# A fused attention and two-layer network on one core: the beginning put in another order

## The chip, the cores and the metric

The kernel runs on one core of a Trainium2 chip. The metric is the device time of one execution in microseconds (us), as a median over runs. Engines are named as the profile names them: PE is TensorE (PEld its weight loads), DVE is VectorE, ACT is ScalarE, POOL is GpSimd, SP is the engine that issues most DMAs.

## What is computed

The reference, cut to what matters (8 batches, 8 heads, 576 tokens, head dimension 64; the layers are 512 to 2048 to 512 over 4608 tokens):

```python
k_p = k.reshape(B, H, Sp, 8, D).mean(axis=3)        # 72 pooled keys
v_p = v.reshape(B, H, Sp, 8, D).mean(axis=3)
scores = scale * np.matmul(q, k_p.transpose(0, 1, 3, 2))
attn = softmax(scores)
x = np.matmul(attn, v_p)                            # -> 4608 tokens x 512
h = x @ moe_w_in
g = np.where(h >= 1, h, np.where(h <= -1, 0.0, (h + 1) ** 2 / 4))
x = g @ moe_w_out
h = x @ moe2_w_in
out = (h / (1 + np.exp(-h))) @ moe2_w_out
```

Everything is fp32.

## The kernel before, in words

**Matmuls of the layers.** Each fp32 product is three passes (lines 742 to 745): both operands are split into a high part in the short fp32 format and a rest ("hi" and "lo"), and hi·hi, hi·lo and lo·hi are summed in PSUM. ACT makes the high part of a weight piece (`split_high`, line 900), POOL or DVE the rest (`split_low`, lines 1352 and 1126). A piece is 128x512; loads are numbered n = 0, 1, 2, ... in the order in which they are used, n = 0 to 3 being the first quarter of the first layer's weights, 4 to 7 its second quarter, 8 onwards (up to 11) pieces of the second.

**Blocks.** 4608 tokens are nine blocks of 512. For each block and layer there are 16 steps: `hidden(B, s)` (12 matmuls of 512 columns), a gate on DVE, ACT and POOL (clamp, square, maximum, high part, rest), and `output(B, s)` (12 matmuls). While a block of layer one runs, the attention of the next batch is computed in slots between its steps: K turns pooled keys, S makes scores, Q turns queries, V multiplies by the pooled values. The tables `FIRST` (block 0, line 41) and `STEADY` (the rest) say which piece of attention stands in which slot. From the end of the beginning on, PE's queue is full.

**The beginning** (PE lines 860 to 889, ACT 1083 to 1113, DVE 1295 to 1339, POOL 1388 to 1403) makes the attention of the first 512 tokens before any block can start. It goes over four pairs of heads, c = 0 to 3, called first to fourth pair here:

1. the pair's keys are pooled (eight rows to one): pairs 0 and 1 by DVE with one reduction (line 1300), pairs 2 and 3 by POOL in three halving adds (`pool_early`, line 376). The values of all four pairs are pooled by POOL, its queue being k2, v0, k3, v1, rest of load 0, v2, rest of load 1, v3, rests of loads 2 to 9;
2. PE transposes keys and queries (`first_keys`, `first_queries`), ACT copies both out of PSUM (lines 1064 and 1069);
3. PE makes the scores (`first_scores`, line 831; 8 matmuls of 144 columns with their weights, line 674) in the banks of `early_s[c]`: ps_y for pairs 0, 2 and 3, ps_h for pair 1;
4. DVE takes the maximum and subtracts it (`first_take`, lines 1140 and 1142), ACT takes the exponential (line 929), DVE sums, inverts and multiplies (`first_normalise`, lines 1148 to 1157);
5. PE transposes the probabilities into ps_a (`first_probs`, line 702), ACT copies them (line 1077), PE multiplies by the values (`first_values`, line 708), ACT makes the high part of the block's input (line 1081) and DVE the rest (`first_input`, line 1211);
6. `first_hidden(c, ...)` are the matmuls of steps 0 to 3 for a quarter of the depth each; they fill PE between the later pairs and then follow without gaps.

Engines work through their queues in the order written; a wait on a semaphore holds everything behind it. Because pair 2's scores reuse ps_y's banks, `first_scores(2)` waits for `prob_made` 1, and pair 3's for `prob_made` 3.

After the beginning, DVE pools the keys of the second batch with two reductions of 72x2048 (`pool_second_keys`, line 1303: `kv_raw` and `second_k`, signals `kv_added` 3 and 6). K for that batch stands in slot 0, ahead of `hidden(0, 4)` and in front of S of unit 0, and waits for `kv_added` 6. The first gates (`first_gates`, ACT line 1013, DVE line 1255) follow behind DVE's two reductions; on ACT the high parts of loads 8 and 9 stand before the gates.

Of the kernel before, what the change touches and what calls it, by code (L numbers as in the profile page):

```python
# [8 lines left out]
ACT = mybir.ActivationFunctionType  # L9
AXIS_X = mybir.AxisListType.X  # L10

P = 128
BLOCK = 512
POOL = 8
PAIRS = 4
# [15 lines left out]
UNITS = 5  # L31
# [6 lines left out]

FIRST = {0: [("K", 0)], 27: [("K", UNITS)]}
for _u in range(UNITS + 1):
    FIRST.setdefault(4 * _u, []).append(("S", _u))
    FIRST.setdefault(4 * _u + 3, []).append(("Q", _u))
# [30 lines left out]

FIRST_HIGH = {1: (10,), 3: (11, 12), 4: (13, 14), 5: (15, 16), 6: (17, 18), 7: (19, 20), 8: (21, 22),
              9: (23, 24), 10: (25, 26), 11: (27, 28), 12: (29, 30), 13: (31,)}
FIRST_LOW_POOL = {2: (11,), 3: (12,), 4: (13,), 5: (15,), 6: (17, 18), 7: (20,), 8: (22,), 9: (24,),
                  10: (26,), 11: (28,), 12: (30,)}
FIRST_LOW_DVE = {4: (10,), 5: (14,), 6: (16,), 7: (19,), 8: (21,), 9: (23,), 10: (25,), 11: (27,), 12: (29,),  # L80
                 13: (31,)}
FIRST_BEGINS = {6: (20, 21, 22, 23), 7: (24, 25, 26), 9: (27, 28), 11: (29, 30), 12: (31,)}
FIRST_POOLING = {3: ((0, 0),), 4: ((0, 1),), 6: ((0, 2),), 8: ((1, 0),), 9: ((1, 1), (1, 2)),
# [9 lines left out]
def build(nc, q, k, v, w_in1, w_out1, w_in2, w_out2, x_dram, y_dram, out):  # L93
# [12 lines left out]
    with ExitStack() as ctx:  # L106
# [91 lines left out]
        first_bank = [ps_h[:, 0, :], ps_h[:, 1, :], ps_y[:, 2, :], ps_y[:, 3, :]]  # L198
        early_kT = [ps_y[:, 2, c * keys:(c + 1) * keys] for c in range(PAIRS)]
        early_qT = ps_y[:, 3, :]  # L200
        early_s = [ps_y, ps_h, ps_y, ps_y]
        early_o = [ps_h[:, 0, :], ps_h[:, 1, :], ps_h[:, 0, :], ps_y[:, 0, :]]


# [85 lines left out]
        ORDER = [0, 1, 2, 3, 8, 9, 10, 11, 4, 5, 6, 7, 12, 13, 16, 17, 18, 19, 14, 15, 20, 21,  # L290
                 24, 25, 26, 27, 22, 23, 28, 29, 30, 31]
        PLACE = [ORDER.index(i) for i in range(W_PIECES)]
        POOL_LOADS = list(range(10)) + [n for loads in FIRST_LOW_POOL.values() for n in loads]

        def w_piece(i):
            quarter, r = divmod(i, KC + 4)
# [358 lines left out]
        def _(pe):  # L655
# [43 lines left out]
            def turn_pair_probs(rows):  # L699
                for r in range(2):  # L700
                    for t in range(TILES):
                        last = nc.tensor.transpose(ps_a[0:keys, r, t * P:(t + 1) * P],  # L702
                                                   rows[:, 2 * t + r, 0:keys], ident[:])
                last.then_inc(pT_made, 1)

# [111 lines left out]

            def first_keys(c):  # L820
                pe.wait_ge(early_added[2 * c], 3)
                transpose_keys(early_kT[c], c).then_inc(kT_made, 1)

            def first_queries(c):
                pe.wait_ge(early_q_landed[c], 32)
                for t in range(TILES):
                    cols = slice(t * P, (t + 1) * P)
                    last = nc.tensor.transpose(early_qT[:, cols], early_q[c][:, cols], ident[:])
                last.then_inc(qT_made, 1)

            def first_scores(c):
                pe.wait_ge(qT_copied, c + 1)
                pe.wait_ge(kT_copied, 2 * c + 2)
                if c >= 2:
                    pe.wait_ge(prob_made, 2 * c - 3)
                pair_scores(early_s[c], c)

            def first_probs(c):
                pe.wait_ge(prob_made, c + 1)
                turn_pair_probs(prob_of[c % 2])  # L840
# [17 lines left out]
                        last.then_inc(h_done, 1)  # L858

            pe.wait_ge(ident_made, 1)  # L860

            for i in range(20):
                nc.tensor.transpose(first_bank[i % 2][:, 0:P], ident[:], ident[:])
            for c in range(2):
                first_keys(c)
                first_queries(c)
                first_scores(c)
            first_keys(2)
            first_queries(2)
            first_probs(0)  # L870
            first_scores(2)
            first_values(0)
            first_probs(1)
            first_keys(3)
            first_queries(3)
            first_values(1)
            first_scores(3)
            first_probs(2)
            first_hidden(0, (2, 3))
            first_values(2)  # L880
# [18 lines left out]
        def _(act):  # L899
# [107 lines left out]
            def split_and_load(s):  # L1007
                for n in FIRST_HIGH.get(s, ()):
                    split_high(n)
                for n in FIRST_BEGINS.get(s, ()):  # L1010
                    load_weight(act, n)

            def first_gates():
                gate_begin(0, 0, 0)
                gate_begin(0, 1, 0)
                gate_high(0, 0)
                gate_high(0, 1)
                split_and_load(1)
                gate_begin(0, 2, 0)
                gate_begin(0, 3, 0)  # L1020
                gate_high(0, 2)
                split_and_load(3)
                attention_slot(0, 0, UNITS)
                gate_begin(0, 4, 0)
                attention_slot(0, 1, UNITS)
                gate_high(0, 3)
                split_and_load(4)
                gate_begin(0, 5, 0)
                gate_high(0, 4)
                attention_slot(0, 4, UNITS)  # L1030
                split_and_load(5)
                gate_high(0, 5)
# [38 lines left out]
            def first_exp(c):  # L1071
                act.wait_ge(scores_taken, c + 1)
                exp_rows(scores_in(early_s[c]))

            def first_probs(c):
                act.wait_ge(pT_made, c + 1)
                nc.scalar.activation(pT_early, ps_a[0:keys, :, :], ACT.Copy).then_inc(pT_copied, 1)

            def first_input(c):
                act.wait_ge(o_made, c + 1)  # L1080
                nc.scalar.activation(x_hi[:, c, :], early_o[c], ACT.Copy).then_inc(x_hi_done, 1)
# [7 lines left out]
            first_queries(2)  # L1089
            first_exp(1)  # L1090
            first_probs(0)
            first_input(0)
            first_exp(2)
            first_probs(1)
            first_keys(3)
            first_queries(3)
            split_high(0)
            first_input(1)
            first_probs(2)
            first_exp(3)  # L1100
            split_high(1)
            first_input(2)
            split_high(2)
            split_high(3)
# [3 lines left out]
            first_input(3)  # L1108
            split_high(6)
            split_high(7)  # L1110
            split_high(8)
            split_high(9)
            first_gates()
            one_block(0, 0, UNITS, start=AHEAD + 2)
            with act.Fori(1, batches - 1) as b:
# [9 lines left out]
        def _(dve):  # L1125
# [129 lines left out]
            def first_gates():  # L1255
                for s in (0, 2):
                    gate_begin(0, s)
                    gate_begin(0, s + 1)
                    gate_end(0, s, 0)
                    gate_end(0, s + 1, 0)  # L1260
                attention_slot(0, 0, UNITS)
                gate_begin(0, 4)
                split_some(4)
                attention_slot(0, 3, UNITS)
                gate_end(0, 4, 0)
                attention_slot(0, 1, UNITS)
                gate_begin(0, 5)
                gate_end(0, 5, 0)
                attention_slot(0, 4, UNITS)
                split_some(5)  # L1270
                attention_slot(0, 5, UNITS)

            def split_some(s):
                for n in FIRST_LOW_DVE.get(s, ()):
                    split_low(n)
# [20 lines left out]
            nc.vector.memset(prob[:, :, keys:PAD], 0.0).then_inc(pad_zero, 1)  # L1296
            dve.wait_ge(pad_zero, 1)
            for c in range(2):
                dve.wait_ge(early_landed[2 * c], 16)
                pool_at_once(nc.vector, early_kv[2 * c], k_sum[:, 2 * c:2 * c + 2, :]  # L1300
                             ).then_inc(early_added[2 * c], 3)

            def pool_second_keys(half):

                if half == 0:
                    dve.wait_ge(kv_landed, 16)
                else:
                    dve.wait_ge(second_k_landed, 16)
                dve.wait_ge(kT_made, 2 * half + 2)
                pool_at_once(nc.vector, (kv_raw, second_k)[half], k_sum[:, 4 * half:4 * half + 4, :]  # L1310
                             ).then_inc(kv_added, 3)

            def first_take(c):
                if c >= 1:
# [10 lines left out]
            first_normalise(0)  # L1325
            first_normalise(1)
            first_take(2)
            first_input(0)
            first_normalise(2)
            first_input(1)  # L1330
            first_take(3)
            first_normalise(3)
            dve.wait_ge(q_tail_landed, 128)
            nc.vector.transpose(qT[:, 0:PAIRS * TAIL], q_tail[:]).then_inc(q_turned, 1)
            first_input(2)
            pool_second_keys(0)
            first_input(3)
            pool_second_keys(1)
            first_gates()
            one_block(0, 0, UNITS, start=AHEAD + 2)  # L1340
            with dve.Fori(1, batches - 1) as b:
# [9 lines left out]
        def _(pool):  # L1351
# [13 lines left out]
            def gate_low(B, s):  # L1365
# [2 lines left out]
                                        g_hi[:, s % G_BUFS, :].bitcast(F32), ALU.subtract  # L1368
                                        ).then_inc(g_lo_done, 1)

            def first_block():
                for s in range(FC):
                    gate_low(0, s)
                    for n in FIRST_LOW_POOL.get(s, ()):
                        split_low(n)
                    for load, stage in FIRST_POOLING.get(s, ()):
                        pool_half(pool, 0, load, stage)
# [20 lines left out]
            pool_early(pool, 2, 1)  # L1398
            split_low(1)
            pool_early(pool, 3, 1)  # L1400
            for n in range(2, 10):
                split_low(n)
            first_block()
            with pool.Fori(1, batches - 1) as b:
                one_block(b, True)
# [28 lines left out]
```

## Time and profile before

| | |
|---|---|
| median of 3 runs | 1679.81 us (1677.75 to 1681.06) |
| the profiled execution, its own time | 1679.0 us |
| its span, first to last instruction | 1677.2 us |
| PE busy | 1665.1 us (99% of the span) |
| DVE, ACT, POOL busy | 652.0, 507.5, 539.0 us |
| mean granted TensorE clock | 0.999 |

A row of a timeline gives the start and the length in us, the engine, the line, the operation, out<-in with partitions x elements, how many instructions it merges, and in brackets the engine's idle time before it and what ended it. Neighbouring instructions of a pipelined engine overlap by some tenths in these rows, so the step from one to the next is a little under the length shown. For the matmuls of 128 partitions the step is 0.23 us at 512 columns.

### The profile page before, as it was taken

Reading aid. Unit: us, or ns where it says so; the run is one execution under the profiler, and the core shown is the slowest. Engines: PE = TensorE matmul, PEld = TensorE weight load, DVE = VectorE, ACT = ScalarE, POOL = GpSimd, SP = SyncE. Lnnn points to the kernel's source line nnn. Section 1 sums busy time; section 2 is a strip of 40 time slices with the busy share of each in tenths; the row PEclk is TensorE's granted clock in tenths of the full one; section 3 lists DMA queues with packets and bytes.
Section 4 is the critical chain, followed back from the end, with each engine's and each line's share of the span. In section 5 each row is a group of like instructions: output and inputs, shape, how many; then the busy total and the mean of one; then the engine's idle time right before and its main releaser. Section 6 shows DMA issues by size and latency. Waiting matters only on the chain.

```text
span 1677.2 us, 21129 instructions
## 1 busy us (share of the span) xinstructions
PE 1665.1 (99%) x7592; PEld 1357.1 (81%) x7592; DVE 652.0 (39%) x901; ACT 507.5 (30%) x858; POOL 539.0 (32%) x418
## 2 busy tenths in 40 slices
PE   7999999999999999999999999999999999999999
PEld 6878787877878787788888888888888888888887
DVE  7875555555555555522464221212121212121211
ACT  4443232323223232322344222223222322222222
POOL 6664434343442434322222222222222222222222
PEclk9999999999999999999999999999999999999999
DMA  8664434344343434310233010101010101010000
GB/s 220 163 164 105 104 109 95 101 99 109 95 109 104 93 101 98 109 58 1 70 125 95 13 51 1 50 0 50 0 50 0 50 0 50 0 50 0 25 0 25
DMA packets 141463, 114.99 MB, mean 69 GB/s; under 512 B 86676, under 2 KB 98068, under 8 KB 141428
## 3 DMA queue, kind: packets, MB, share of 16 engines
q1 hardware_dynamic: 139700, 111.38, 24.1%
q10 hardware_dynamic: 1728, 3.15, 0.6%
q8 instruction: 21, 0.34, 0.1%
q14 instruction: 14, 0.11, 0.0%
HBM read 74.65 MB, written 39.85 MB: 68 GB/s over the span
## 4 chain that ended last, share of the span: by engine, by line
PE 98%; DVE 1%; DMA 1%; ACT 0%; issue 0%; SPq 0%; DVEq 0%; ACTq 0%
PE ps_y L743 16%; PE ps_y L744 16%; PE ps_y L745 16%; PE ps_h L743 15%; PE ps_h L745 15%; PE ps_h L744 15%; PE ps_a L674 2%; PE ps_h L708 1%; DMA early_k<-in_k_dram 0%; PE ps_a L695 0%; PE ps_h L729 0%; PE ps_a L708 0%; PE ps_a L702 0%; DMA y_dram<-y_sb 0%; PE ps_y L674 0%; PE ps_a L659 0%
## 5 line engine op out<-in xcount | busy, mean ns | idle before, releaser
L1367 POOL TENSOR_TENSOR g_lo<-g_tmp,g_hi 128x512 fp32r<-128x512 f32 x286 | 370.4, 1295 | 995.1 <-ACT g_hi L991 995.1
L743 PE MATMUL ps_h<-x_hi,win_hi 128*128 128x512 f32 x1144 | 445.9, 390 | 0.2 <-DVE g_tmp L1237 0.2
L744 PE MATMUL ps_h<-x_lo,win_hi 128*128 128x512 f32 x1144 | 445.1, 389 | 0.0
L745 PE MATMUL ps_h<-x_hi,win_lo 128*128 128x512 f32 x1144 | 445.1, 389 | 0.0
L1237 DVE TENSOR_TENSOR g_tmp<-g_tmp,ps_h 128x512 f32<-128x512 f32 x144 | 99.0, 688 | 579.7 <-ACT g_tmp L981 579.7
L743 PEld LDWEIGHTS ps_h<-x_hi,win_hi 128*128 128x128 f32 x1144 | 214.6, 188 | 46.9 <-issue 1.2
L745 PEld LDWEIGHTS ps_h<-x_hi,win_lo 128*128 128x128 f32 x1144 | 214.8, 188 | 44.7
L744 PEld LDWEIGHTS ps_h<-x_lo,win_hi 128*128 128x128 f32 x1144 | 214.8, 188 | 44.5
L991 ACT ACTIVATE g_hi<-g_tmp 128x512 fp32r<-128x512 f32 x286 | 180.3, 630 | 188.1 <-DVE g_tmp L1237 102.9
L743 PE MATMUL ps_y<-g_hi,wout_hi 128*128 128x512 f32 x576 | 228.6, 397 | 0.0
L744 PE MATMUL ps_y<-g_lo,wout_hi 128*128 128x512 f32 x576 | 224.6, 390 | 0.0
L745 PE MATMUL ps_y<-g_hi,wout_lo 128*128 128x512 f32 x576 | 224.2, 389 | 0.0
L743 PE MATMUL ps_y<-wout_hi,g_hi 128*128 128x512 f32 x576 | 224.1, 389 | 0.0
L744 PE MATMUL ps_y<-wout_lo,g_hi 128*128 128x512 f32 x576 | 224.1, 389 | 0.0
L745 PE MATMUL ps_y<-wout_hi,g_lo 128*128 128x512 f32 x576 | 224.1, 389 | 0.0
L984 ACT ACTIVATE g_tmp<-g_tmp 128x512 f32<-128x512 f32 x142 | 89.7, 632 | 416.1 <-DVE g_tmp L1226 416.1
L981 ACT ACTIVATE g_tmp<-ps_h 128x512 f32<-128x512 f32 x144 | 86.1, 598 | 421.6 <-PE ps_h L745 421.6
L1226 DVE TENSOR_SCALAR g_tmp<-ps_h 128x512 f32<-128x512 f32 x142 | 97.0, 684 | 225.3 <-PE ps_h L745 223.2
L743 PEld LDWEIGHTS ps_y<-g_hi,wout_hi 128*128 128x128 f32 x576 | 108.1, 188 | 44.7 <-issue 22.7
L373 POOL TENSOR_TENSOR kv_raw<-kv_raw 72x1024 f32<-72x1024 f32 (+1 forms) x56 | 103.0, 1839 | 115.7 <-DMA kv_raw<-in_k_dram 75.6
L1233 DVE SCALAR_TENSOR_TENSOR g_tmp<-g_tmp,ps_h 128x512 f32<-128x512 f32 x142 | 97.5, 687 | 76.0 <-ACT g_tmp L984 73.6
L745 PEld LDWEIGHTS ps_y<-g_hi,wout_lo 128*128 128x128 f32 x576 | 108.1, 188 | 23.1
(130 smaller groups left out, 1216.2 us busy)
## 6 DMA issues: line engine op xcount, KB each, us to landing
p_dram<-w_raw SPq DMA_DIRECT2D x24, 384.0 KB, 2.3
x_raw<-y_dram SPq DMA_DIRECT2D x18, 512.0 KB, 4.5
kv_raw<-in_k_dram SPq DMA_DIRECT2D x15, 576.0 KB
kv_raw<-in_v_dram SPq DMA_DIRECT2D x15, 576.0 KB
x_raw<-x_dram SPq DMA_DIRECT2D x16, 512.0 KB, 4.5
out_dram<-y_sb SPq DMA_DIRECT2D x32, 256.0 KB, 2.1
q_pair<-in_q_dram SPq DMA_DIRECT2D x120, 64.0 KB, 4.9
pT<-p_dram SPq DMA_DIRECT2D x56, 128.0 KB
```

What stands on the lines that cost most here:

```text
L373: return eng.tensor_tensor(dst if stage == 2 else raw[:, :, 0:width], raw[:, :, 0:width], raw[:, :, width:2 * width], ALU.add)
L674: last = mm(banks[:, t // 2, at:at + 2 * keys], qT[:, t * P:(t + 1) * P], kT[:, c, :, :].rearrange("p r k -> p (r k)"), start=True, stop=True)
L743: mm(dst, w_h, a_h, start=first, stop=False)
L744: mm(dst, w_h, a_l, start=False, stop=False)
L745: return mm(dst, w_l, a_h, start=False, stop=last)
L981: nc.scalar.activation(t, ps_h[:, s % 2, :], ACT.Sigmoid).then_inc(sigmoid_done, 1)
L984: nc.scalar.activation(t, t, ACT.Square, bias=1.0).then_inc(square_done, 1)
L991: nc.scalar.activation(g_hi[:, s % G_BUFS, :], t, ACT.Copy).then_inc(g_hi_done, 1)
L1226: nc.vector.tensor_scalar(t, bank_of(B, s), -1.0, 1.0, ALU.max, ALU.min).then_inc(ramp_done, 1)
L1233: nc.vector.scalar_tensor_tensor(out=t, in0=t, scalar=0.25, in1=h, op0=ALU.mult, op1=ALU.max).then_inc(g_done, 1)
L1237: nc.vector.tensor_tensor(t, t, h, ALU.mult).then_inc(g_done, 1)
L1367: nc.gpsimd.tensor_tensor(g_lo[:, s % G_BUFS, :], gate_place(B, s), g_hi[:, s % G_BUFS, :].bitcast(F32), ALU.subtract).then_inc(g_lo_done, 1)
```

## The change

- PE: `first_scores(2)` moves from behind `first_probs(0)` to ahead of it, into ps_a, where pair 3's scores go too; the transposed probabilities move from ps_a to two banks of ps_y; pair 2's scores no longer wait for `prob_made` 1. Keys and queries of pair 3 come ahead of the first values, and pair 3's scores ahead of `first_values(1)`. 14 transposes of `ident` whose results nobody reads are added, 8 ahead of pair 2's scores and 6 behind them; the 20 at the very start all go to one bank.
- DVE: the keys of pairs 0 and 1 are pooled in three halving adds instead of one reduction; `first_normalise(2)` goes ahead of `first_input(0)`, `first_take(3)` ahead of `first_input(1)`; the turn of the last 64 tokens' queries goes to the end; only the first half of the second batch's keys stays, so that the gates follow at once; the rest of load 9 comes to DVE, that of load 10 goes to POOL.
- POOL: the second half of the second batch's keys (`second_k`), in three adds, between the rests of loads 7 and 8.
- K of the second batch moves from slot 0 to slot 1, behind `hidden(0, 4)`.
- ACT: the exponential of pair 2 and the high part of load 0 go ahead of the first input; the high parts of loads 8 and 9 go in between the first gates.

```diff
-FIRST = {0: [("K", 0)], 27: [("K", UNITS)]}
+FIRST = {1: [("K", 0)], 27: [("K", UNITS)]}
-FIRST_LOW_POOL = {2: (11,), ...
+FIRST_LOW_POOL = {1: (10,), 2: (11,), ...
-FIRST_LOW_DVE = {4: (10,), 5: (14,), ...
+FIRST_LOW_DVE = {5: (14,), ...
-        early_s = [ps_y, ps_h, ps_y, ps_y]
+        early_s = [ps_y, ps_h, ps_a, ps_a]
+        early_p = ps_y[0:keys, 0:2, :]
             def first_scores(c):
...
-                if c >= 2:
-                    pe.wait_ge(prob_made, 2 * c - 3)
+                if c == 3:
+                    pe.wait_ge(prob_made, 3)
@@ TensorE
-            for i in range(20):
-                nc.tensor.transpose(first_bank[i % 2][:, 0:P], ident[:], ident[:])
+            warm(20, first_bank[0][:, 0:P])
...
             first_queries(2)
+            warm(8, ps_a[:, 0, 0:P])
+            first_scores(2)
+            warm(6, early_qT[:, 0:P])
             first_probs(0)
-            first_scores(2)
+            first_keys(3)
+            first_queries(3)
             first_values(0)
             first_probs(1)
-            first_keys(3)
-            first_queries(3)
+            first_scores(3)
             first_values(1)
-            first_scores(3)
             first_probs(2)
@@ ScalarE
             first_probs(0)
+            first_exp(2)
+            split_high(0)
             first_input(0)
-            first_exp(2)
-            first_probs(1)
             first_keys(3)
             first_queries(3)
-            split_high(0)
+            first_probs(1)
+            split_high(1)
             first_input(1)
+            first_exp(3)
             first_probs(2)
-            first_exp(3)
-            split_high(1)
...
-            split_high(8)
-            split_high(9)
@@ ScalarE, first_gates
+                gate_begin(0, 2, 0)
+                split_high(8)
+                gate_begin(0, 3, 0)
+                split_high(9)
+                gate_high(0, 2)
                 split_and_load(1)
-                gate_begin(0, 2, 0)
-                gate_begin(0, 3, 0)
-                gate_high(0, 2)
@@ VectorE
-                dve.wait_ge(early_landed[2 * c], 16)
-                pool_at_once(nc.vector, early_kv[2 * c], ...)
+                pool_early(dve, c, 0)
...
             first_take(2)
+            first_normalise(2)
             first_input(0)
-            first_normalise(2)
+            first_take(3)
             first_input(1)
-            first_take(3)
             first_normalise(3)
+            first_input(2)
+            pool_second_keys()
+            first_input(3)
             dve.wait_ge(q_tail_landed, 128)
             nc.vector.transpose(qT[:, 0:PAIRS * TAIL], q_tail[:]).then_inc(q_turned, 1)
-            first_input(2)
-            pool_second_keys(0)
-            first_input(3)
-            pool_second_keys(1)
@@ VectorE, first_gates
+                split_low(9)
                 gate_begin(0, 4)
-                split_some(4)
                 attention_slot(0, 3, UNITS)
+                attention_slot(0, 1, UNITS)
                 gate_end(0, 4, 0)
-                attention_slot(0, 1, UNITS)
@@ GpSimd
+            def pool_second_keys():
+                pool.wait_ge(second_k_landed, 16)
+                pool.wait_ge(kT_made, PAIRS)
+                for stage in range(3):
+                    pool.wait_ge(kv_added, 3 + stage)
+                    pool_stage(nc.gpsimd, second_k, stage, k_sum[:, 4:8, :]).then_inc(kv_added, 1)
...
-            for n in range(2, 10):
-                split_low(n)
+            split_low(2)
...
+            split_low(7)
+            pool_second_keys()
+            split_low(8)
```

## Rows read from the trace of the kernel before

**Rows 1.** The page: busy time, and the chain that ended last by engine.

```profile
PE 1665.1 (99%) x7592; PEld 1357.1 (81%) x7592; DVE 652.0 (39%) x901; ACT 507.5 (30%) x858; POOL 539.0 (32%) x418
PE 98%; DVE 1%; DMA 1%; ACT 0%; issue 0%; SPq 0%; DVEq 0%; ACTq 0%
```

**Rows 2.** Stretches: start:end, length, busy us of each engine, PEclk, DMA.

```profile
30.00:42.00 12.00, 12.00 (x63) 9.07 (x63) 11.65 (x10) 7.65 (x14) 11.84 (x11) 1.00 0.79 201
...
15.90:17.90 2.00, 1.96 (x10) 1.76 (x11) 1.80 (x4) 0.01 (x1) 1.84 (x4) 0.52 1.06 288
```

**Rows 3.** Timeline of PE in the beginning and at slots 0 and 8.

```profile
1.54 4.43 PE L863 MATMUL ps_h<-ident 128*128 128x128 f32 x20 [1.54 <-POOL ident L1390]
...
12.93 0.60 PE L828 MATMUL ps_y<-ident,early_q 128*128 128x128 f32 x4
15.94 1.92 PE L702 MATMUL ps_a<-ident,prob 128*72 128x128 f32 x8 [2.41 <-DVE prob L1157]
17.65 2.01 PE L674 MATMUL ps_y<-kT,qT 128*128 128x144 f32 x8
...
24.25 1.22 PE L674 MATMUL ps_y<-kT,qT 128*128 128x144 f32 x8 [0.20 <-DVE prob L1157]
25.30 1.04 PE L702 MATMUL ps_a<-ident,prob 128*72 128x128 f32 x8
...
28.45 1.08 PE L708 MATMUL ps_h<-pT,v_sum 72*64 72x512 f32 x4 [0.72 <-issue]
...
41.24 0.42 PE L659 MATMUL ps_a<-ident,k_sum 72*128 72x72 f32 x4
...
65.99 1.24 PE L674 MATMUL ps_a<-kT,qT 128*128 128x144 f32 x8
```

**Rows 4.** Timeline of DVE in the first 66 us.

```profile
7.64 1.90 DVE L388 TENSOR_REDUCE k_sum<-early_k 72x128 f32<-72x1024 f32 x1 [1.25 <-DMA early_k<-in_k_dram]
...
17.05 0.76 DVE L1157 TENSOR_TENSOR g_tmp<-ps_h,row_inv 128x576 f32<-128x576 f32 x1
19.76 0.76 DVE L1140 TENSOR_REDUCE row_max<-ps_y 128x8 f32<-128x576 f32 x1 [1.96 <-PE ps_y L674]
...
35.65 3.89 DVE L388 TENSOR_REDUCE k_sum<-second_k 72x256 f32<-72x2048 f32 x1
...
46.56 0.68 DVE L1132 TENSOR_TENSOR wout_lo<-w_early,wout_hi 128x512 fp32r<-128x512 f32 x1
...
49.24 0.46 DVE L1157 TENSOR_TENSOR prob<-prob,row_inv 128x288 f32<-128x288 f32 x1
...
55.93 2.28 DVE L1132 TENSOR_TENSOR win_lo<-w_early,win_hi 128x512 fp32r<-128x512 f32 x1
...
58.91 2.98 DVE L1151 TENSOR_SCALAR row_sum<-row_sum 128x8 f32<-128x8 f32 x1
...
65.23 0.69 DVE L1176 STREAM_TRANSPOSE qT<-q_pair 128x512 f32<-128x512 f32 x1
```

**Rows 5.** Timeline of ACT: queries of pair 2, probabilities of pair 2.

```profile
13.62 0.60 ACT L1069 ACTIVATE qT<-ps_y 128x512 f32<-128x512 f32 x1
...
26.38 1.02 ACT L1077 ACTIVATE pT<-ps_a 72x1024 f32<-72x1024 f32 x1 [1.48 <-PE ps_a L702]
```

**Rows 6.** Timeline of POOL: pooled keys and values, rests of loads.

```profile
10.16 2.06 POOL L373 TENSOR_TENSOR early_k<-early_k 72x512 f32<-72x512 f32 x2 [8.68 <-DMA early_k<-in_k_dram]
...
24.49 1.28 POOL L1358 TENSOR_TENSOR win_lo<-w_raw,win_hi 128x512 fp32r<-128x512 f32 x1 [4.10 <-ACT win_hi L918]
...
27.90 0.46 POOL L373 TENSOR_TENSOR v_sum<-early_v 72x128 f32<-72x128 f32 x1
```

**Rows 7.** Groups of POOL's adds by shape over the whole span: busy us, mean ns.

```profile
L373 POOL TENSOR_TENSOR kv_raw<-kv_raw 72x1024 f32<-72x1024 f32 x28 | 66.9, 2390 | 114.3 <-DMA kv_raw<-in_k_dram 75.6 <-DMA kv_raw<-in_v_dram 38.7
L373 POOL TENSOR_TENSOR kv_raw<-kv_raw 72x512 f32<-72x512 f32 x28 | 36.1, 1288 | 1.4
...
L373 POOL TENSOR_TENSOR k_sum<-kv_raw 72x256 f32<-72x256 f32 x14 | 10.3, 737 | 0.2
```

More of the change, by code:

```diff
@@ L77 @@
               9: (23, 24), 10: (25, 26), 11: (27, 28), 12: (29, 30), 13: (31,)}
-FIRST_LOW_POOL = {2: (11,), 3: (12,), 4: (13,), 5: (15,), 6: (17, 18), 7: (20,), 8: (22,), 9: (24,),
+FIRST_LOW_POOL = {1: (10,), 2: (11,), 3: (12,), 4: (13,), 5: (15,), 6: (17, 18), 7: (20,), 8: (22,), 9: (24,),
                   10: (26,), 11: (28,), 12: (30,)}
-FIRST_LOW_DVE = {4: (10,), 5: (14,), 6: (16,), 7: (19,), 8: (21,), 9: (23,), 10: (25,), 11: (27,), 12: (29,),
+FIRST_LOW_DVE = {5: (14,), 6: (16,), 7: (19,), 8: (21,), 9: (23,), 10: (25,), 11: (27,), 12: (29,),
                  13: (31,)}
@@ L292, in build @@
         PLACE = [ORDER.index(i) for i in range(W_PIECES)]
-        POOL_LOADS = list(range(10)) + [n for loads in FIRST_LOW_POOL.values() for n in loads]
+        POOL_LOADS = list(range(9)) + [n for loads in FIRST_LOW_POOL.values() for n in loads]
         def w_piece(i):
@@ L701, in turn_pair_probs @@
                     for t in range(TILES):
-                        last = nc.tensor.transpose(ps_a[0:keys, r, t * P:(t + 1) * P],
+                        last = nc.tensor.transpose(early_p[:, r, t * P:(t + 1) * P],
                                                    rows[:, 2 * t + r, 0:keys], ident[:])
@@ L816, in first_block, with warm @@
                     attention_slot(0, s + 13, UNITS)
+            def warm(n, place):
+                for _ in range(n):
+                    nc.tensor.transpose(place, ident[:], ident[:])
             def first_keys(c):
@@ L1076, in first_probs @@
                 act.wait_ge(pT_made, c + 1)
-                nc.scalar.activation(pT_early, ps_a[0:keys, :, :], ACT.Copy).then_inc(pT_copied, 1)
+                nc.scalar.activation(pT_early, early_p, ACT.Copy).then_inc(pT_copied, 1)
             def first_input(c):
@@ L1298, in _ @@
             for c in range(2):
-                dve.wait_ge(early_landed[2 * c], 16)
[L1300 to L1311, printed above, removed]
+                pool_early(dve, c, 0)
+            def pool_second_keys():
+                dve.wait_ge(kv_landed, 16)
+                dve.wait_ge(kT_made, 2)
+                pool_at_once(nc.vector, kv_raw, k_sum[:, 0:4, :]).then_inc(kv_added, 3)
             def first_take(c):
@@ L1369, in gate_low, with pool_second_keys @@
                                         ).then_inc(g_lo_done, 1)
+            def pool_second_keys():
+                pool.wait_ge(second_k_landed, 16)
[3 more added lines that the diff above has]
+                    pool_stage(nc.gpsimd, second_k, stage, k_sum[:, 4:8, :]).then_inc(kv_added, 1)
             def first_block():
@@ L1400, in _ @@
             pool_early(pool, 3, 1)
-            for n in range(2, 10):
-                split_low(n)
+            split_low(2)
+            split_low(3)
+            split_low(4)
+            split_low(5)
+            split_low(6)
+            split_low(7)
+            pool_second_keys()
+            split_low(8)
             first_block()
```

## The prediction, as it was made before the changed kernel was seen

> **What bounds the kernel now.** The page first: PE is busy 1665.1 us of 1677.2 and makes up 98% of the chain that ended last [rows 1], so only time in which PE stands still, or runs at its lower clock, can be won: 12.1 us of idle time in all. By stretches, PE is busy without a gap from 30 us on (12.00 of 12.00) [rows 2]; nearly all that can be won lies ahead of that, and from 30 us on the order counts only where it could open a gap. In the timeline of PE the beginning shows three losses [rows 3]. The probabilities of pair 0 come after 2.41 us without work. They and pair 2's scores then run at a granted clock of 0.52 of full in 15.9 to 17.9 [rows 2], that is at 1.2 GHz and not at 2.4: 1.92 and 2.01 us, where the same work later takes 1.04 and 1.22 [rows 3]. And the third values start only at 28.45 [rows 3].
>
> What the reader should follow is DVE. It finishes pair 1 at 17.81 and stands idle 1.96 us until pair 2's scores come at 19.76 [rows 4]. From there the chain is pair 2's take, exponential and normalising, pair 3's scores at 24.25 [rows 3], copy of pair 2's probabilities on ACT at 26.38 [rows 5], values. The values at 28.45 also needed v2 from POOL, ready at 27.90 + 0.46 = 28.36 [rows 6]; both must come earlier.
>
> **The parts, one by one.**
>
> *Keys in steps.* One reduction took 1.90 us [rows 4]. The adds are of 512, 256 and 128 elements. A two-input DVE operation took 0.68 us at 512 and 0.46 at 288 [rows 4], so about 0.15 + 1.04 ns per element (the 576 row, 0.76, fits): 0.68, 0.43, 0.29, and two handovers of 0.04: 1.48, a gain of 0.41 us. Pair 1's keys landed for 7.64 in either case; its turn and scores, and DVE's end with pair 1, come 0.41 earlier: 17.40. Bounds: no gain, if 72 partitions of strided input cost more, and 0.5.
>
> In the trace a two-input DVE operation that ran beside POOL took 2.28 us, not 0.68 [rows 4]. POOL's first add stands at 10.16, where its keys landed [rows 6], and pair 1's adds end at 9.12, so none should meet. The Trainium skill (SBUF — State Buffer, "Who interferes with whom") says why one asks here: a VectorE operation with two SBUF inputs contends with a GpSimd one that reads SBUF, a reduction never does. The trace agrees on the first (2.28 against 0.68), and the rule speaks against this edit; had POOL started in time, the edit would lose and not gain.
>
> *The transposes.* Four transposes at 12.93 took 0.60 us [rows 3], with 0.27 for the last one a step of 0.11. The first 20 went at 4.43/20 = 0.22 [rows 3]. Having had work just before, the 14 should go at 0.11: 0.9 us from 13.42 on, then 0.7. Pair 2's queries are copied at 13.62 + 0.60 = 14.22 [rows 5], so the 8 delay the scores by 0.1: 14.31 to 15.55. The 6 end at 16.1, against prob 0 at 15.48 (15.89 less 0.41); probabilities of pair 0 run 16.1 to 17.1 at 2.4 GHz, now 15.94 to 17.86. At 0.22 each (upper bound) the scores end at 16.5, these at 18.8, and ACT's exponential behind their copy is 0.8 late.
>
> *Pair 2's scores early.* DVE takes them without a pause, at 17.31, not 19.76: **2.45 us** earlier. That is the main term. Taking ends at 18.87; ACT has copied pair 0's probabilities by 18.1 and makes the exponential 18.92 to 19.56; DVE, its input step now behind, normalises 19.62 to 21.62 (0.79 + 0.21 + 0.24 + 0.76). Before, this ended at 24.10.
>
> *Pair 3.* POOL has k3 at 17.84, as before. PE: keys and queries 17.9 to 18.6, values 0 until 19.5, probabilities of pair 1 until 20.4. ACT: high part of load 0 until 20.1, input 0 until 20.6, keys, then queries of pair 3 until 21.56. PE starts the scores at 21.68 for both reasons (24.25 before, 2.57 earlier). DVE takes them 23.0 to 24.55, ACT the exponential until 25.24, then copies pair 2's probabilities until 26.16. Values 2 start at 26.22, not 28.45 [rows 3]: **2.23 us** earlier. On POOL the rest of load 0 waited until 24.49 for ACT [rows 6]; now it starts at 20.4, so v2 is ready at 24.2, v3 at 28.0. PE's matmuls in between need x_lo 1 (22.2), x_lo 2 (25.2) and the rest of load 1 (25.4), all in time.
>
> *From values 2 to slot 0.* PE had no gap from here; its 12.79 us to the K at 41.24 [rows 3] stay, so its queue reaches slot 0 at 39.0. Needed on the way: probabilities of pair 3 at 27.3 (PE there at 28.0), their copy at 30.1 (PE at 31.05), the rests of loads 2 and 3 at 31.0, x_lo 4 at 33.3 (PE at 36.3). DVE's first reduction of second keys, 3.9 us, lies at 28.6 to 32.5. SP waits for its `kv_added` 3 only behind DMA issues that end long after.
>
> *Second keys on POOL, K behind hidden(0, 4).* The reduction of 3.89 us at 35.65 [rows 4] goes; POOL's rests of loads 4 to 7 follow ACT at 31.0 to 36.0, then the adds: 2.39 + 1.29 + 0.74 = 4.4 us [rows 7], until 40.4. PE reaches K at 39.0 + 0.65 (scores of unit 0) + 12 x 0.23 = 42.4: 2.0 us of slack. Slot 0 would have made it wait 1.4. ACT's high parts over second_k (load 10 on) wait for the same signal and come at 43.
>
> *Gates at once.* They cost nothing and win nothing on PE by themselves. DVE starts them with the first bank ready at 37.1; gate 0 is done at 39.2, `hidden(0, 4)` needs it at 39.7; POOL's rest of load 8 ends at 42.9, of gate 0 at 44.2, `output(0, 0)` is at 45.6. Half a us is the smallest slack. The rest of load 9 on DVE may be held by POOL (bounds 0.68 and 2.28, end at 46.0 at the latest) and is needed at 48.4. Behind it stand gate 4 and unit 0's probabilities, whose users are over 2 us off.
>
> **Sum**: 0.41 (inside the 2.45), 2.45 carried as 2.23 to PE's gapless stretch, nothing after: 2.2 us. The profiled execution would be 1679.0 - 2.2 = 1676.8, its span 1675.0; the median of before is 0.8 above its profiled execution, so 1679.81 - 2.2 = **1677.6 us**, 0.13% less. A measurement of this kernel can tell about 0.2% (3.4 us) from no change; the three runs of before span that much themselves.
>
> **Rivals.**
>
> *POOL holds DVE (slower).* Place: unit 1's pass behind slot 4. A DVE operation of 8 elements took 2.98 us beside POOL [rows 4], one of 512 elements 2.28. The queries for slot 8 were turned at 65.23 + 0.69 = 65.92, and PE took them at 65.99 [rows 3]: no slack. The whole train must move by 2.2 us; DVE follows the scores of slot 4, so it should. But POOL now has 4.4 us more to do and no pause at 48, and if DVE meets one more operation like that, slot 8 waits 2.8 us and the kernel takes 1679.81 - 2.2 + 2.8 = 1680.4. It decides once DVE's pass gets over 2.2 us longer than now. For it: zero slack. Against: the pass holds 5.2 us of such waits already, more than POOL's phase need give.
>
> *POOL's chain is late at K.* If the adds end after 42.4, each us there is lost: 1 us late gives 1678.6, 2.2 late no change. For it: POOL has ten operations in a row and DMA landings behind them; against: 2.0 us slack.
>
> *The clock falls anyway.* PE still has pauses near 0.9 us around 12 us and 21 us. At half rate pair 0's probabilities take 1.9 us; their copy ends at 19.0, DVE is not held, ACT's queries of pair 3 are 0.3 late: 1677.9. In the trace the clock fell behind 2.41 idle us; no pause here is that long. The Trainium skill (TensorE: Matmul & The Clock Gate, "HAM oscillation — how this bites in real kernels") says that TensorE is throttled again when idle; the trace agrees. By that rule the transposes are the cure, but by my sum they are worth only 0.3 us, since DVE is the chain there.
>
> *More than summed.* If ACT's handovers are shorter and PE's 0.7 us pause ahead of values 2 vanishes otherwise too, 3 to 3.5 us: 1676.5.
>
> *Nothing that can be told*: the beginning is 2% of the time and the gain is as small as the scatter; this is inside the forecast.
>
> **Chances.** Forecast as summed 0.62; clock 0.08; late at K, still within 0.2%, 0.08; POOL holds DVE 0.10; more than summed 0.12. With about 1 us of scatter on each median: faster by over 0.2% 0.18, within 0.2% 0.76, slower by over 0.2% 0.06. The range runs from the fifth case with scatter, 1675.4, to the slower rival's 1680.4.
>
> **What would show it.** PE's row of 2.41 us idle gone and the probabilities of pair 0 near 1.04 us; DVE's L1140 of pair 2 at about 17.3 with no idle time ahead; three adds of 0.68, 0.43, 0.29; values 2 near 26.2; the K rows near 42.4 without a wait; PE at slot 8's scores near 63.8. Wrong: a PE wait on POOL k_sum, on DVE qT, or a granted clock of 0.5 past 12 us.

## The result, and the profile after

22 runs of the changed kernel stand beside 22 of the kernel before: 1676.44 us median (1675.79 to 1683.96) against 1680.42 (1677.69 to 1683.53). The ratio of the two is 0.9983, with a 95% interval of 0.9977 to 0.9988: 2.9 us less, between 2.0 and 3.9. That is clear of noise and, by the ratio itself, under the 0.2% that the prediction set as its bound; the end of the interval lies a little over it. The two plain medians stand 4.0 us apart and the means 3.1, so the size of the gain is known to about 1 us and no better. The profiled execution took 1677.96 us (span 1676.2), only 1.0 us less than the one before.

The page's busy line and its chain by engine (as in [rows 1]):

```profile
PE 1664.5 (99%) x7606; PEld 1356.6 (81%) x7606; DVE 651.6 (39%) x904; ACT 507.8 (30%) x858; POOL 543.6 (32%) x421
PE 98%; DVE 1%; POOL 0%; DMA 0%; SPq 0%; issue 0%; ACT 0%; DVEq 0%
```

Stretches (start:end, length, busy us and instructions of each engine, PEclk, DMA share, GB/s; as in [rows 2]): one of the kernel before, then two of the changed kernel:

```profile
16.00:20.00 4.00, 4.00 (x18) 3.42 (x20) 1.94 (x5) 1.02 (x1) 3.69 (x6) 0.58 1.07 287
```

```profile
12.60:16.00 3.40, 3.04 (x26) 2.94 (x27) 3.23 (x8) 1.59 (x4) 3.24 (x5) 1.00 1.00 237
16.00:20.00 4.00, 3.14 (x23) 1.90 (x22) 3.13 (x6) 2.35 (x4) 3.76 (x5) 1.00 1.07 242
```

PE's timeline (as in [rows 3]):

```profile
13.51 1.04 PE L825 MATMUL ps_a<-ident 128*128 128x128 f32 x8
14.43 1.25 PE L676 MATMUL ps_a<-kT,qT 128*128 128x144 f32 x8
15.51 0.82 PE L825 MATMUL ps_y<-ident 128*128 128x128 f32 x6
16.16 1.04 PE L704 MATMUL ps_y<-ident,prob 128*72 128x128 f32 x8
...
26.05 1.08 PE L710 MATMUL ps_h<-pT,v_sum 72*64 72x512 f32 x4
...
38.91 0.71 PE L697 MATMUL ps_a<-kT,qT 128*64 128x144 f32 x8
42.45 0.42 PE L661 MATMUL ps_a<-ident,k_sum 72*128 72x72 f32 x4
...
65.44 1.25 PE L676 MATMUL ps_a<-kT,qT 128*128 128x144 f32 x8 [1.63 <-DVE qT L1183]
```

DVE's timeline (as in [rows 4]):

```profile
7.20 1.15 DVE L375 TENSOR_TENSOR early_k<-early_k 72x512 f32<-72x512 f32 x2 [1.19 <-DMA early_k<-in_k_dram]
8.38 0.29 DVE L375 TENSOR_TENSOR k_sum<-early_k 72x128 f32<-72x128 f32 x1
...
16.87 0.75 DVE L1147 TENSOR_REDUCE row_max<-ps_a 128x8 f32<-128x576 f32 x1
...
53.59 6.60 DVE L1139 TENSOR_TENSOR win_lo<-w_early,win_hi 128x512 fp32r<-128x512 f32 x1
...
64.69 0.69 DVE L1183 STREAM_TRANSPOSE qT<-q_pair 128x512 f32<-128x512 f32 x1
```

And POOL's, with the second keys (as in [rows 6, 7]):

```profile
35.86 3.79 POOL L375 TENSOR_TENSOR second_k<-second_k 72x1024 f32<-72x1024 f32 x2
39.72 0.74 POOL L375 TENSOR_TENSOR k_sum<-second_k 72x256 f32<-72x256 f32 x1
```

The clock is full from 12.6 on, the probabilities of pair 0 take 1.04 us (1.92 before), DVE takes pair 2 at 16.87 with no idle time (19.76 before), values 2 start at 26.05 (28.45), and PE reaches slot 0 at 38.91. Before, slot 0 began with K at 41.24, so it is reached 2.33 us earlier. K comes at 42.45 and waits for nothing. So far PE's rows are the predicted ones to 0.2 us, and DVE's take of pair 2 is 0.44 earlier than forecast. Then DVE's rest of load 14 is held 6.60 us beside POOL, the queries of slot 8 are ready only at 65.38, and PE waits 1.63 us: 2.33 - 1.63 = 0.7 of the 1.0 us between the spans. The profile shows an execution in which the slower rival took place in part.

How often? The runs have no trace, but each has its mean granted clock. Number and median time by clock, for the 100 executions of before that ran beside the experiments (one at 9220 us left out) and for the 33 of the changed kernel (22 and the 11 of e5):

```
mean clock      1.000          0.999          0.998          0.997          0.996
before, 100     23: 1678.85    42: 1678.54    13: 1679.53    14: 1680.93    8: 1681.51
changed, 33     26: 1676.20     6: 1677.97     1: 1683.96    -              -
```

Before is at 0.998 or lower in 35 of 100 executions, with a median of 1680.83, against 1679.12 of all 100; the changed kernel is in 1 of 33. The profile of before (0.999) was one of its better executions. But the clock is not all: the 23 executions of before at 1.000 are no faster than the 42 at 0.999, and some of them take 1683 us. No trace shows what those lost.

### The profile page after: what moved, and what is told of

The parts are those of the page before. It is cut to its first block, busy times and chain, and to the rows that moved or that the text cites. A ratio compares the mean times of both kernels' runs of the same rounds, so it can differ in the third digit from the quotient of the medians.

```text
span 1676.2 us, 21162 instructions
## 1 busy us (share of the span) xinstructions
PE 1664.5 (99%) x7606; PEld 1356.6 (81%) x7606; DVE 651.6 (39%) x904; ACT 507.8 (30%) x858; POOL 543.6 (32%) x421
## 4 chain that ended last, share of the span: by engine, by line
PE 98%; DVE 1%; POOL 0%; DMA 0%; SPq 0%; issue 0%; ACT 0%; DVEq 0%
PE ps_y L745 16%; PE ps_y L746 16%; PE ps_y L747 16%; PE ps_h L745 15%; PE ps_h L747 15%; PE ps_h L746 15%; PE ps_a L676 2%; PE ps_h L710 2%; DMA early_k<-in_k_dram 0%; DVE win_lo L1139 0%; PE ps_a L697 0%; PE ps_h L731 0%; PE ps_a L710 0%; POOL early_k L375 0%; PE ps_a L661 0%
```

## The experiments

Each kernel ran 11 or 12 times beside the kernel before, on one of three chips. The medians of before there were 1679.60 (e1 to e4), 1678.85 (e5 to e8), 1679.43 (e9 to e12). The changed kernel itself ran with e5 to e8 only. Where a loss against it is given for e1 to e4 or e9 to e12, it is a difference of medians from different chips, against 1676.44 and 1676.11. Ratios are to the kernel before, with 95% intervals.

### The changed kernel again (e5)

> The changed kernel itself, unchanged, on the same chip as the runs it is compared with here. Theory 1 (the opening gives 2.3 us in every execution, the rest of the measured 2.9 us is clock falls that before has and this has not): ratio 0.998 to 0.9985, most executions at 1676 to 1677. Theory 2 (the first comparison was lucky): ratio 0.999.

1676.11 us, ratio 0.9988 (0.9979 to 0.9997); seven of 11 runs lie between 1675.88 and 1676.12. The ratio is at theory 2's figure, but this interval and the first (0.9977 to 0.9988) touch, and before was 1.6 us faster on this chip than in the first comparison. The two theories are not told apart: most executions lie at 1676, as theory 1 has it. What is steady is the changed kernel, with medians of 1676.11 and 1676.44. In the profile (span 1674.1) slot 0 is reached at 38.73, and the rest of load 14 is held only so long that nobody waits:

```profile
53.40 2.91 DVE L1139 TENSOR_TENSOR win_lo<-w_early,win_hi 128x512 fp32r<-128x512 f32 x1
...
60.84 0.69 DVE L1183 STREAM_TRANSPOSE qT<-q_pair 128x512 f32<-128x512 f32 x1
```

The queries are ready at 61.5, PE comes at 63.47. The spans of the two profiles of the same kernel differ by 2.1 us, 1.6 of it this hold.

### What keeps the clock: transposes out (e2), early scores out (e6), both out (e9)

```diff
# e2
-            warm(8, ps_a[:, 0, 0:P])
             first_scores(2)
-            warm(6, early_qT[:, 0:P])
# e6
-            warm(8, ps_a[:, 0, 0:P])
-            first_scores(2)
-            warm(6, early_qT[:, 0:P])
+            warm(14, ps_a[:, 0, 0:P])
             first_probs(0)
+            first_scores(2)
# e9: as e6, without warm(14, ...)
```

> The changed kernel without the 14 unread transposes. Theory 1, the prediction's: the clock falls to half for one stretch behind 13 us, pair 0's probabilities take 1.9 us and the queue reaches slot 0 about 0.3 us later; time 0.3 us over the changed kernel, ratio to before 0.9985. Theory 2 (the clock is why the median moved by more than the profiled execution's 1.0 us): granted clock under 1.00 for several us in the opening in many executions, time 1.5 to 3 us over the changed kernel and a wide spread, ratio to before 0.999 to 1.000.

> The changed kernel with pair 2's scores put back behind the probabilities of pair 0; all 14 transposes stay, ahead of both, and the banks stay as changed. Theory 1 (the early scores are the main term, through DVE's take of pair 2): DVE takes pair 2 1.2 to 1.5 us later than in the changed kernel (16.87), PE reaches slot 0 1.2 to 1.5 us later than 38.9, ratio to before 0.9990 to 0.9993. Theory 2 (what counts is that PE has work and keeps its clock; where it stands matters little): within 0.4 us of the changed kernel, ratio 0.9985 or less.

> The changed kernel with pair 2's scores put back behind the probabilities of pair 0 and without the 14 transposes. Theory 1 (early scores and transposes are two ways to the same end, keeping PE's clock behind 13 us; either alone gave all but 0.3 us): both gone, the clock is at half for about 3.4 us, probabilities and scores of pairs 0 and 2 take 1.9 and 2.0 us, slot 0 is reached 1.3 to 2 us later than 38.9, median 1.5 to 2 us over the changed kernel (1676.1 to 1676.4), most executions at a mean clock of 0.999. Theory 2 (they are not the same and were small each): at most 0.6 us over it.

e2: 1677.01 us, ratio 0.9987 (0.9979 to 0.9996); its profile (slot 0 at 39.23) is at full clock although PE is busy only 1.98 of 4 us in 12 to 16. So the fall of the clock in theory 1 did not come, and theory 2 is wrong. Slot 0 is reached 0.32 us after the first profile's 38.91, but there the keys of pair 2 had also come 0.32 earlier (PE's row at 12.96, here at 13.28): with the scores early, the profile shows no price for the missing transposes. e6: 1676.27 us, ratio 0.9991 (0.9982 to 1.0), seven of 11 runs between 1676.17 and 1676.28, 0.2 to 0.3 us above e5 on the same chip (medians, lowest). DVE takes pair 2 at 17.15, not 16.87, and slot 0 is reached at 39.05. Theory 1 for e6, a loss of 1.2 to 1.5 us, is wrong. e9: 1678.67 us, ratio 0.9997 (0.9988 to 1.0006): nearly all of the gain is gone, somewhat more than theory 1 had. 9 of its 11 runs lie above 1677.9, where 7 of the 33 of the changed kernel do. Its profile, one stretch and PE's timeline:

```profile
16.00:20.00 4.00, 4.00 (x20) 3.77 (x18) 1.81 (x5) 1.02 (x1) 3.69 (x6) 0.50 1.06 279
```

```profile
15.53 1.92 PE L704 MATMUL ps_y<-ident,prob 128*72 128x128 f32 x8 [2.21 <-DVE prob L1162]
17.24 2.13 PE L676 MATMUL ps_a<-kT,qT 128*128 128x144 f32 x8
19.16 0.33 PE L661 MATMUL ps_y<-ident,k_sum 72*128 72x72 f32 x1
20.27 1.53 PE L710 MATMUL ps_h<-pT,v_sum 72*64 72x512 f32 x4
...
41.36 0.71 PE L697 MATMUL ps_a<-kT,qT 128*64 128x144 f32 x8
```

After 2.21 us of waiting PE works at 1.2 GHz, everything on it takes 1.5 to 1.9 times as long, and slot 0 comes at 41.36, as late as before. (Another 0.9 us of this execution is a wait of PE on a gate between 800 and 1200 us, far from the edit.) Early scores and transposes are two covers of the same hole: with either in place the other is worth 0.2 to 0.9 us, which the runs hardly tell from nothing, with both gone 2.2 to 2.6 (against 1676.44 and 1676.11).

### The second keys and K (e7, e10)

```diff
# e7
-FIRST = {1: [("K", 0)], 27: [("K", UNITS)]}
+FIRST = {0: [("K", 0)], 27: [("K", UNITS)]}
# e10, on DVE, behind the turn of the last queries
+            pool_second_half()
             first_gates()
# e10, on POOL
-            pool_second_keys()
             split_low(8)
```

In e10 `pool_second_half` is the reduction of `second_k` as before.

> The changed kernel with K of the second batch back in slot 0, second keys still on POOL. Theory 1, the prediction's: PE comes to slot 0 at 38.9 and POOL's adds end at 40.4, so PE waits 1.4 to 1.5 us there, time 1.4 us over the changed kernel, ratio about 0.999. Theory 2 (the wait only takes the place of the one at slot 8 of the changed kernel's profile): a wait of 1.4 us at slot 0, no wait at slot 8, time within 0.3 us of the changed kernel.

> The changed kernel with the second half of the second keys back on DVE, as a reduction of 3.9 us between the turn of the last queries and the gates; K stays in slot 1. Theory 1 (moving it to POOL is what lets the gates follow in time once the opening is shorter): DVE starts gate 0 at about 37.6 instead of 37.0, or later where the last queries land late; hidden(0, 4) waits up to 1 us for gate 0; time 0.3 to 1 us over the changed kernel. Theory 2 (no user is that early): same time within 0.2 us.

e7: 1678.83 us, ratio 0.9996 (0.9986 to 1.0005). The longest waits of PE in its profile:

```profile
PE ps_y L661 <- POOL k_sum L375: 2.5, 2, 1.6
PE ps_a L661 <- POOL k_sum L375: 1.7, 1, 1.7
```

The second row is K in slot 0, predicted at 1.4. The runs lie 1.5 us (lowest against lowest) to 2.7 us (medians) over e5. In the profile (span 1676.5, 2.4 over e5's) 1.7 us is this wait, and 0.5 is that PE came to slot 0 later, at 39.24 for 38.73; there is no wait at slot 8. What made the medians differ by 1.0 us more than the wait has no row.

e10: 1678.75 us, ratio 1.0 (0.9991 to 1.0009), more than either theory had. Waits of PE and DVE's timeline:

```profile
PE ps_h L745 <- DVE g_tmp L1240: 1.7, 1, 1.7
...
PE ps_a L676 <- DVE qT L1183: 0.8, 1, 0.8
```

```profile
35.82 0.43 DVE L1343 STREAM_TRANSPOSE qT<-q_tail 128x256 f32<-128x256 f32 x1
37.91 3.82 DVE L390 TENSOR_REDUCE k_sum<-second_k 72x256 f32<-72x2048 f32 x1 [1.66 <-issue]
41.66 1.27 DVE L1233 TENSOR_SCALAR g_tmp<-ps_h 128x512 f32<-128x512 f32 x2
```

DVE stands 1.66 us ahead of the reduction, gate 0 starts only behind it, and `hidden(0, 4)` waits 1.7 us for it. This execution also lost clock between 11 and 18 us, after late keys, and slot 8 waited 0.8 us behind a rest of load 14 that was held 5.73 us. The 11 runs are the better measure, and they have the whole gain gone; 8 of them lie above 1677.9. e11 below, on the same chip, took 1676.44.

Why more than the up to 1 us of theory 1? It let the reduction start as soon as DVE was free. But the second keys land late: in e12's profile DVE waits for them too, and starts only at 34.78.

```profile
34.78 3.90 DVE L388 TENSOR_REDUCE k_sum<-second_k 72x256 f32<-72x2048 f32 x1 [0.90 <-DMA second_k<-in_k_dram]
```

From there gate 0 could start at 38.7, where e5 starts it at 36.80; less the half us of slack that the prediction found, that is an estimated wait of 1.4 us even in a good execution. The lowest runs differ by 1.2 (1677.09 against 1675.88). The move to POOL, which the prediction costed at nothing, is what lets the rest of the gain reach PE.

### From the other side: the kernel before with transposes (e3, e12)

```diff
# e3, in the kernel before
             first_queries(2)
+            for i in range(12):
+                nc.tensor.transpose(ps_a[:, 0, 0:P], ident[:], ident[:])
             first_probs(0)
# e12: as e3, and
-            dve.wait_ge(q_tail_landed, 128)
-            nc.vector.transpose(qT[:, 0:PAIRS * TAIL], q_tail[:]).then_inc(q_turned, 1)
             first_input(2)
...
             pool_second_keys(1)
+            dve.wait_ge(q_tail_landed, 128)
+            nc.vector.transpose(qT[:, 0:PAIRS * TAIL], q_tail[:]).then_inc(q_turned, 1)
             first_gates()
```

> The kernel before, with 12 unread transposes between the queries of pair 2 and the probabilities of pair 0, nothing else. Theory 1: the probabilities of pair 0 and pair 2's scores go at full clock (1.04 and 1.25 us, not 1.92 and 2.01), DVE takes pair 2's scores at about 18.1 and not 19.76, values 2 come 1 to 1.6 us earlier but need v2 from POOL, whose rest of load 0 waits for ACT: gain 1 to 1.6 us, ratio 0.9992. Theory 2 (the clock costs a typical execution of before more than its profile shows): gain 2 us or more and a narrower spread, ratio 0.9988 or less.

> The kernel before with 12 unread transposes ahead of the probabilities of pair 0 (as in e3) and the turn of the last 64 tokens' queries put behind both reductions of the second keys. Theory 1 (e3 lost its gain again to the late queries and then to the second keys on DVE): no PE wait on x_lo, waits of 0.5 to 1.5 us in sum at slot 0 and gate 0 stay; 0.5 to 1 us faster than e3's 1677.98, ratio 0.9985. Theory 2 (the rest of the loss is the second keys alone): as e3.

e3: 1677.98 us, ratio 0.9987 (0.9978 to 0.9996), or 1.6 us by the medians: the ratio speaks for theory 2, the medians for theory 1. In its profile the pair 0 probabilities take 1.07 us, pair 2 is taken at 17.93 (19.76 before), and values 2 come at 26.66, 1.8 us earlier than in the profile of before. But in that execution (1681.31 us, the slowest of 11) it was all given back between 30 and 48 us. Waits of PE, the row of DVE behind them, and a stretch:

```profile
PE ps_h L743 <- DVE g_tmp L1235: 1.0, 1, 1.0
PE ps_h L743 <- DVE x_lo L1213: 0.8, 1, 0.8
...
PE ps_a L659 <- DVE k_sum L388: 0.7, 1, 0.7
```

```profile
32.23 0.45 DVE L1336 STREAM_TRANSPOSE qT<-q_tail 128x256 f32<-128x256 f32 x1 [3.96 <-DMA q_tail<-in_q_dram]
```

```profile
44.00:48.00 4.00, 4.00 (x13) 3.16 (x12) 3.24 (x6) 3.77 (x8) 3.44 (x3) 0.64 0.76 212
```

The queries of the last 64 tokens landed at 32.2, DVE stood 3.96 us for them, and the third input and both reductions stood behind. The waits come to 2.5 us, and behind the last of them (0.96 us, until 43.48) PE also works at a mean clock of 0.64 from 44 to 48. e12, with that turn moved, took 1677.61 us, ratio 0.9991 (0.9981 to 1.0002): 0.4 us under e3 by the medians, within the scatter. In its profile slot 0 begins with K at 39.39, 1.85 us earlier than in before's, so that 12 transposes and one moved turn bring most of the 2.33 us of the whole change. There is no wait on x_lo; one of 0.7 us on gate 0 is left, since the reduction of `second_k` waited 0.90 us for its own DMA and ended at 38.68. Its four best runs are 1676.45 to 1676.67, and the best is 0.7 us over the changed kernel's best.

### The turn of the last queries (e11)

```diff
             first_normalise(3)
+            dve.wait_ge(q_tail_landed, 128)
+            nc.vector.transpose(qT[:, 0:PAIRS * TAIL], q_tail[:]).then_inc(q_turned, 1)
             first_input(2)
```

(and taken out ahead of `first_gates()`, in the changed kernel)

> The changed kernel with DVE's turn of the last 64 tokens' queries put back ahead of the third input. Theory 1 (the DMAs of these queries land late in some executions, at 32.2 in the profile of e3, and then hold the third input and all behind it; this is the part of the gain that the prediction costed at nothing): DVE idle up to 3 us on q_tail, PE waits on x_lo and on gates by 1 to 2 us in such executions, median 0.5 to 2 us over the changed kernel and a wider spread. Theory 2 (the landing is early nearly always): no change in the median, a few executions late.

1676.44 us, ratio 0.9989 (0.9977 to 1.0). DVE waits even in this good execution:

```profile
28.59 0.45 DVE L1335 STREAM_TRANSPOSE qT<-q_tail 128x256 f32<-128x256 f32 x1 [1.68 <-DMA q_tail<-in_q_dram]
```

but PE reaches slot 0 at 38.69 and waits for nothing there: with the second keys gone from DVE its queue still has 2.7 us to spare ahead of gate 0. Theory 2 holds for the median. Whether a landing at 32 us would hurt the changed order was not seen.

### POOL's hold on DVE at slot 8 (e1, e8, e4)

```diff
# e1 in the changed kernel, e4 in the kernel before
-FIRST_LOW_POOL = {... 5: (15,), ...
+FIRST_LOW_POOL = {... 5: (14, 15), ...
-FIRST_LOW_DVE = {... 5: (14,), 6: (16,), ...
+FIRST_LOW_DVE = {... 6: (16,), ...
# e8
-    FIRST.setdefault(4 * _u + 3, []).append(("Q", _u))
+    FIRST.setdefault(4 if _u == 1 else 4 * _u + 3, []).append(("Q", _u))
```

> The changed kernel, with the rest of load 14 moved from DVE (where it took 6.60 us beside POOL, and PE waited 1.63 us for the queries of slot 8) to POOL's step 5. Theory 1 (the opening gives 2.3 us in every execution, and POOL's hold on DVE takes some of it back in some executions): no PE wait at slot 8, queries turned before PE comes, profiled execution 1.6 us under the changed kernel's 1677.96, about 1676.3; the median moves less, to about 0.998 of before. Theory 2 (the hold only moves to DVE's next operation beside POOL, the 8-element one of unit 1): PE waits 0.5 to 1.6 us at slot 8 all the same.

> The changed kernel with the turn of the queries for slot 8 moved on DVE from slot 7 to slot 4, ahead of the operations that POOL holds. Theory 1 (the hold costs PE only through these queries): no PE wait at slot 8 however long DVE is held; no execution between 1677.5 and 1678 at full clock; median 0 to 0.5 us under the changed kernel. Theory 2 (something else behind the held operation is late too, gate 6 or the probabilities): PE waits elsewhere by 1 us or more, no gain.

> The kernel before, with the rest of load 14 moved from DVE to POOL's step 5, nothing else. Theory 1 (POOL's hold on DVE costs a typical execution of before 1 to 2 us at slot 8, which its profile with no wait did not show): ratio 0.9990 to 0.9995, a narrower spread. Theory 2 (before never loses anything there, its excess is the clock in the opening): ratio 1.0000, spread as before.

e1: 1677.38 us, ratio 0.9988 (0.9978 to 0.9998), no gain over the changed kernel. Theory 2 is half right: the hold moved, to another operation than the one it named, and PE did not wait at slot 8. The profiled execution took 1677.43 all the same, since its opening, which is that of the changed kernel, ran in part at half clock (see the last section) and reached slot 0 only at 40.02.

```profile
57.34 5.29 DVE L1164 TENSOR_TENSOR prob<-prob,row_inv 128x576 f32<-128x576 f32 x1
```

e4: 1678.51 us, ratio 0.9995 (0.9986 to 1.0003), with the same operation held 5.28 us; not told apart from no change. e8: 1676.79 us with one execution of 4782 us left out, ratio 0.9993 (0.9982 to 1.0004). Its profile has no wait at slot 8, but DVE's ops were held no longer than 2.26 us there, so the case that it was made for did not come up, and nothing was gained that the runs can show. The hold reached PE in two profiles (1.63 us in the changed kernel's first, 0.8 in e10's); how often it does is open.

No version here beats the changed kernel beyond the scatter.

## Why the prediction came out right, and where not

- **Size and sign.** 2.2 us forecast, 2.9 (2.0 to 3.9) measured; 1677.6 forecast, 1676.44 measured. That is the figure of the rival "more than summed" (1676.5), but not by its reasons: the opening gave 2.33 us at slot 0, not 3 to 3.5.
- **Keys in steps**: two adds in 1.15, the third 0.29, 1.47 in all for the predicted 1.48. They met no POOL operation (POOL's first is at 10.32). In this trace pair 1's keys also landed at 7.20, 0.4 earlier than in before's; that is scatter, since DVE starts on them between 7.10 and 7.64 in the profiles of e1, e2 and e5 to e8. So part of DVE's 0.44 ahead of the forecast is luck.
- **Transposes at 0.11 us each**: 8 took 1.04 with the last one's 0.27. Right.
- **"Pair 2's scores early ... That is the main term", 2.45 us.** This is the step that failed, as an account of the cause: what was won there is mostly clock, and the order is one of two ways to it. The time of DVE's row was right (17.31 forecast, 16.87 measured), but putting the scores back (e6) moved it only to 17.15 and cost 0.2 to 0.3 us. DVE's 1.96 us pause in [rows 4] was for the most part the clock: probabilities and scores took 1.92 and 2.01 us, and at full clock 1.07 and 1.15 to 1.25, so the scores would have ended 1.6 us earlier in their old place; in e3, where they did, the pause is 0.29. The prediction had both rows and put the price on the order. That 2.2 us came out of it all the same is because the early scores keep the clock as well: e2, without transposes, has the gain.
- **"The clock falls anyway", 0.3 us, and "by my sum they are worth only 0.3".** True in size with the scores early: e2 lies 0.6 to 0.9 us over the two measurements of the changed kernel, with overlapping intervals, though its profile shows no fall of the clock. But the two covers were never costed together; with neither (e9) the loss is 2.2 to 2.6 us. The clause "no pause here is that long" was also unsafe, see the last section.
- **"Gates at once. They cost nothing and win nothing on PE", and the move of the second keys.** Wrong in its meaning. The slack was worked out for the changed order; against the alternative that the edit replaces (e10) it is worth 2.3 to 2.6 us, because the shorter opening brings PE to gate 0 before DVE is done with the second reduction, which must wait for its keys besides. e12 shows the same in the kernel before (0.7 us).
- **K behind hidden(0, 4)**: adds until 40.46 for 40.4 predicted, K at 42.45 for 42.4; slot 0 would have cost 1.7 (1.4 predicted).
- **The slower rival**, POOL holding DVE at slot 8: it took place in the profiled execution, with 6.60 us on the 512-element operation whose 2.28 it had quoted, and cost 1.63 us for the 2.8 feared; in e10's it cost 0.8. In the other profiles of changed kernels it did not reach PE. Its "zero slack" does not hold for the new order: in e5 the queries of slot 8 are ready 1.9 us before PE comes.
- **The excess over 2.2 us.** Between the two profiles the opening gives 2.33, which lies inside the measured 2.0 to 3.9. The median of before is 1.4 us above its profile's 1679.0 (22 runs), and the table by clock gives a part of it: a third of its executions lose more clock than the profiled one did, and the changed kernel hardly does. Where their clock falls is argued, not shown: e9 and e10, whose profiled executions have 0.998, lose it in the opening, but e3 lost it behind waits at slot 0 and gate 0. No trace of such an execution of before was taken.

## What to carry to other kernels

When two edits fill the same pause, leave one out, then the other, then both: here leaving out one cost 0.2 to 0.9 us, and leaving out both cost 2.2 to 2.6. A saving in an early stage arrives only if the next engine's queue is cleared to match, so cost an edit that "wins nothing" against the order that it replaces and not only against the path as it will be. And where a gain is 0.15%, one profile per kernel misleads: the two profiles of the same changed kernel differ by 2.1 us.

## What the runs showed of the hardware

The clock fell after pauses much shorter than the 2.41 us of [rows 3]. In e1's profile the longest pause between PE's first instruction and the fall is 0.86 us; the mean granted clock from 6 to 12 is 0.72, and pair 0's scores take 2.18 us for 1.25:

```profile
6.17 0.28 PE L661 MATMUL ps_y<-ident,k_sum 72*128 72x72 f32 x1 [0.86 <-DVE k_sum L375]
6.28 0.60 PE L835 MATMUL ps_y<-ident,q_pair 128*128 128x128 f32 x4
7.63 2.18 PE L676 MATMUL ps_y<-kT,qT 128*128 128x144 f32 x8 [0.74 <-ACT qT L1078]
```

In other executions of the same code the clock stays full there (e5), even behind pauses of 1.5 us (e2), so the same pauses do not always have the same effect. In e3 it fell behind pauses of 0.66 and 0.96 us that came close together.

A DVE operation with two inputs in SBUF beside a POOL that never rests can be held far longer than one POOL operation: 6.60, 5.73 (e10), 5.29 and 5.28 us, where POOL's own took 1.3 to 2.4. POOL is not spared either: a subtraction beside it took 1.72 for 1.29. How long a given operation is held changes between executions: the rest of load 14 began at 53.59 and was held 6.60 us in one profile of the changed kernel, and at 53.40 and 2.91 us in the other. In e1 and e4, where POOL has that rest, another operation was held.
